# One fused attention, dense and routed-expert kernel: TensorE's dense loop unrolled, and the order of work changed where the dense part hands over to the experts

## The edit

TensorE's slots 15 to 191 become straight code with constant semaphore values; the other engines keep their loops. The second product of the last three slots, before of the last two, takes its `g_hi` matmuls before it waits for `g_lo`. The first expert tile is turned inside the last second product, after the `g_hi` matmuls of two of the three groups, and tile 1 is turned after the first half of tile 0's hidden product instead of before it. ScalarE's rounding of the second piece of w1 moves from before slot 46 to after the copy of tile 0. The last block gets a buffer of its own, `last_rows`, so that ScalarE's copy of it no longer waits for the scatters of the block before; these are issued ahead of slots 44, 45 and 46, with GpSimd's `g_lo` work between them, where they were issued in slots 44 and 45, two of them back to back. VectorE's wait for the last scatters moves up by one tile. The diff, without one hunk that only renames `yrow`:

```diff
--- before.py
+++ after.py
@@ -255,7 +255,13 @@
     q_normal = nc.alloc_sbuf_tensor_at("q_normal", [SP, UPB, R, 2 * HD], F32, offset=g_at)
 
     tail_ps = A, Bk, y_ps[1]
-    tail_yT = nc.alloc_sbuf_tensor_at("tail_yT", [P, GPB, D], F32, offset=g_at + 9216)
+    tail_yT = nc.alloc_sbuf_tensor_at("tail_yT", [P, GPB, D], F32, offset=g_at)
+    last_rows = nc.alloc_sbuf_tensor_at("last_rows", [P, GPB, ROW], F32, offset=y_at - 4 * GPB * ROW - 8)
+
+    def rows_of(j):
+
+        return last_rows if isinstance(j, int) and j == NBLK - 1 else yrow
+
 
     scratch = nc.dram_tensor("scratch", [ROWS, ROW], F32, kind="Internal").ap()
     q_d, k_d, v_d = (x.rearrange("b h s d -> (b h) s d") for x in (q, k, v))
@@ -515,9 +521,9 @@
         sp.wait_ge(first_known, 1)
         e0 = sp.value_load(e_first[0:1, 0:1], min_val=0, max_val=E - 1)
         load_w1(e0)
+        row0 = sp.value_load(e_row[0:1, 0:1], min_val=0, max_val=ROWS - KNOWN * P)
         sp.wait_ge(h_ready, NCH + PRIME)
         sp.wait_ge(rows_stored, 16 * GPB * (NBLK - 2))
-        row0 = sp.value_load(e_row[0:1, 0:1], min_val=0, max_val=ROWS - KNOWN * P)
         for j in range(KNOWN):
             sp.dma_start(xrow[:, j], scratch[ds(row0 + j * P, P), :]).then_inc(row_in[j], 16)
         load_w2(e0)
@@ -607,12 +613,15 @@
             c = s % FC1
             if isinstance(m, int) and m == 0 and s < FC1 and s % 2 == 0:
                 pe.wait_ge(wo_lo_done, s // 2 + 1)
-            if isinstance(m, int) and m * SUPER + s >= NCH - 2:
+            if isinstance(m, int) and m * SUPER + s >= NCH - 3:
                 pe.wait_ge(ghi_ready, done(m, s))
                 for g in range(GPB):
                     t = slice(g * P, (g + 1) * P)
                     mm(y_ps[g], g_hi[:, s % 3, t], wo_hi[:, c], start=False, stop=False)
                     mm(y_ps[g], g_hi[:, s % 3, t], wo_lo[:, c], start=False, stop=False)
+                    if m * SUPER + s == NCH - 1 and g == 1:
+                        pe.wait_ge(g_ready, done(m, s, -1))
+                        rows_T(0, 0)
                 pe.wait_ge(glo_ready, done(m, s))
                 for g in range(GPB):
                     t = slice(g * P, (g + 1) * P)
@@ -699,7 +708,7 @@
 
             pe.wait_ge(y_copied, j * 3 + (g + 4))
             for dc in range(DC):
-                last = nc.tensor.transpose(bank[:, dc * P:(dc + 1) * P], yrow[:, g, dc * P:(dc + 1) * P], ident[:])
+                last = nc.tensor.transpose(bank[:, dc * P:(dc + 1) * P], rows_of(j)[:, g, dc * P:(dc + 1) * P], ident[:])
             last.then_inc(yT_ready, 1)
 
         def tail_logits(j, g, bank, y_T):
@@ -772,12 +781,8 @@
                 last = nc.tensor.transpose(ps[:, 0, dc * P:(dc + 1) * P], xrow[:, j, dc * P:(dc + 1) * P], ident[:])
             last.then_inc(t_ready, 1)
 
-        def first_rows_T():
-
-            pe.wait_ge(g_ready, done(3, SUPER - 2))
-            rows_T(0, 0)
-
-        walk(pe, slot, {SUPER - 1: first_rows_T})
+        for c in range(FILL, NCH):
+            slot(c // SUPER, c % SUPER)
 
         def hidden(t, j, hf, w, e):
 
@@ -838,8 +843,8 @@
             return after
 
+        hidden(0, 0, 0, 0, 0)
         rows_T(1, 1)
-        hidden(0, 0, 0, 0, 0)
         for g in range(GPB):
             rows_turned(NBLK - 1, g, tail_ps[g])
         hidden(0, 0, 1, 0, 0)
@@ -962,10 +967,10 @@
 
             j = m * 3 + s // FC1
             act.wait_ge(l2_done, done(m, s))
-            if not isinstance(j, int) or j > 0:
+            if not isinstance(j, int) or 0 < j < NBLK - 1:
                 act.wait_ge(rows_stored, j * (16 * GPB))
             for g in range(GPB):
-                nc.scalar.copy(yrow[:, g, 0:D], y_ps[g]).then_inc(y_copied, 1)
+                nc.scalar.copy(rows_of(j)[:, g, 0:D], y_ps[g]).then_inc(y_copied, 1)
 
         def split_hi(what, i):
 
@@ -997,8 +1002,11 @@
             act.wait_ge(t_ready, t + 1)
             nc.scalar.copy(t_hi[:, j % 2], ps[:, 0].rearrange("p (c n) -> p c n", c=DC)).then_inc(thi_ready, 1)
 
-        walk(act, slot, {SUPER - 5: lambda: hi_of_first(0), SUPER - 2: lambda: hi_of_first(1),
-                         SUPER - 1: lambda: t_split(0, 0)})
+        def first_turned():
+            t_split(0, 0)
+            hi_of_first(1)
+
+        walk(act, slot, {SUPER - 5: lambda: hi_of_first(0), SUPER - 1: first_turned})
 
 
@@ -1232,8 +1240,8 @@
                 dve.wait_ge(p_exp, j + 1)
                 link(V.tensor_reduce(gsum[:], rt[:], axis=AX.X, op=ALU.add))
                 link(V.tensor_scalar_add(gsum[:], gsum[:], 1e-9))
-                V.reciprocal(yrow[:, :, GATE], gsum[:])
-                V.tensor_copy(yrow[:, :, DEST].bitcast(I32), rows[:, ds(j * GPB, GPB)])
+                V.reciprocal(rows_of(j)[:, :, GATE], gsum[:])
+                V.tensor_copy(rows_of(j)[:, :, DEST].bitcast(I32), rows[:, ds(j * GPB, GPB)])
 
                 dve.wait_ge(rank_ready, j + 1)
                 ranks = C[:, 0:GPB * E].rearrange("p (g e) -> p g e", g=GPB)
@@ -1241,6 +1249,8 @@
                 link(V.tensor_tensor(run[:], run[:], C[:, GPB * E:(GPB + 1) * E], ALU.add))
                 link(V.tensor_tensor(lgs[:], lgs[:], oneh[:], ALU.mult))
                 link(V.tensor_reduce(mx[:], lgs[:], axis=AX.X, op=ALU.add))
+                if isinstance(j, int) and j == NBLK - 1:
+                    dve.wait_ge(rows_stored, 16 * GPB * j)
                 V.tensor_copy(dest[:], mx[:]).then_inc(dest_ready, 1)
 
@@ -1507,13 +1517,13 @@
                 weights(t, T_SECOND, (2, 3))
 
         dve.wait_ge(tab_ready, 1)
+        dve.wait_ge(rows_stored, 16 * GPB * NBLK)
         h_split(1, 1)
         scaled(0, 0, None)
 
         t_split(3, 3)
         h_split(2, 2)
         weights(0, T_NEW, (0, 1))
-        dve.wait_ge(rows_stored, 16 * GPB * NBLK)
         scaled(1, 1, None)
 
         t_split(4, 0)
@@ -1573,22 +1583,16 @@
                 G.tensor_tensor(nrm[:], ss[:], half[:], ALU.pow).then_inc(nrm_ready, 1)
             elif what == "scatter":
 
+                if isinstance(j, int) and j == NBLK - 2:
+                    return
                 if g == 0:
                     pool.wait_ge(dest_ready, j + 1)
                     hold(pool)
-                if isinstance(j, int) and j == NBLK - 2:
-                    if g == 1:
-                        scatter(1)
-                        scatter(2)
-                    elif g == 0:
-                        scatter(0)
-                else:
-                    scatter(g)
-
-        def scatter(g):
+                scatter(j, g)
+
+        def scatter(j, g):
             G.indirect_dma_start(scratch, bass.IndirectOffsetOnAxis(ap=dest[:, g:g + 1].bitcast(U32), axis=0),
-                                 yrow[:, g], None).then_inc(rows_stored, 16)
-
+                                 rows_of(j)[:, g], None).then_inc(rows_stored, 16)
 
         def embeddings(i):
             pool.wait_ge(en_ss, 1)
@@ -1604,7 +1608,13 @@
             if at_:
                 route(*at_, route_part)
 
-        walk(pool, slot)
+        def first_rows_out():
+            pool.wait_ge(dest_ready, NBLK - 1)
+            hold(pool)
+            scatter(NBLK - 2, 0)
+
+        walk(pool, slot, {SUPER - 4: first_rows_out, SUPER - 3: lambda: scatter(NBLK - 2, 1),
+                          SUPER - 2: lambda: scatter(NBLK - 2, 2)})
         route_part("norms", NBLK - 1, 0)
         for g in range(GPB):
             route_part("scatter", NBLK - 1, g)
```

More of the change, by code:

```diff
@@ L1206, in route_part @@
                 for g in range(GPB):
-                    V.tensor_tensor_reduce(C[:, 0:D], yrow[:, g, 0:D], yrow[:, g, 0:D], 1.0, 0.0,
+                    V.tensor_tensor_reduce(C[:, 0:D], rows_of(j)[:, g, 0:D], rows_of(j)[:, g, 0:D], 1.0, 0.0,
                                            ALU.mult, ALU.add, accum_out=ss[:, g:g + 1]).then_inc(ss_ready, 1)
```

## What the kernel has to compute

```python
def _attn_ref(q, k, v) -> np.ndarray:          # q, k, v: (8, 8, 576, 64)
    q_s = q - np.max(q, axis=-1, keepdims=True)
    q_s = np.exp(q_s)
    q_s = q_s / (np.sum(q_s, axis=-1, keepdims=True) + 1e-09)
    k_s = k - np.max(k, axis=2, keepdims=True)
    k_s = np.exp(k_s)
    k_s = k_s / (np.sum(k_s, axis=2, keepdims=True) + 1e-09)
    kv = np.einsum('bhsd,bhse->bhde', k_s, v)
    return np.einsum('bhsd,bhde->bhse', q_s, kv).astype(np.float32)

def _moe_ref(x, w_in, w_out) -> np.ndarray:    # x: (4608, 512), w_in: (512, 2048)
    h = x @ w_in
    g = h - np.tanh(h)
    return (g @ w_out).astype(np.float32)

def _moe2_ref(x, expert_emb, tau, w1, w2) -> np.ndarray:   # 8 experts, w1: (8, 512, 1024)
    ...
    logits = xn @ en.T / tau                   # of normed rows and embeddings
    expert_idx = np.argmax(logits, axis=1)
    ...
    for e in range(E):
        mask = expert_idx == e
        if not mask.any():
            continue
        h = np.maximum(x[mask] @ w1[e], 0.0)
        out[mask] = gate_w[mask, None] * (h @ w2[e])
    return out.astype(np.float32)
```

## Baseline

| | |
|---|---|
| time, median of 3 | 1433.05 us (1432.52 to 1435.44) |
| profiled execution, its own time | 1435.76 us |
| its span | 1433.8 us |
| PE busy | 1411.8 us (98%) |
| DVE, ACT, POOL busy | 905.3, 767.2, 393.4 us |
| share of the chain that ended last | PE 94%, DVE 2%, issue 1%, POOL 1%, ACT 1% |
| instruction fetches, queues q8 and q14 | 131 packets, 1.59 MB |

### Its profile

How to read it: one execution, slowest core, us unless ns; L and a number is a source line. 1 busy time by engine, 2 the same in 40 slices (tenths; PEclk the granted TensorE clock), 3 DMA queues, 4 the chain that set the end, 5 groups by cost and what they waited for, 6 DMA issues and landing times.

```text
span 1433.8 us, 27060 instructions
## 1 busy us (share of the span) xinstructions
PE 1411.8 (98%) x8124; PEld 1218.9 (85%) x8125; DVE 905.3 (63%) x1761; ACT 767.2 (54%) x1574; POOL 393.4 (27%) x345
## 2 busy tenths in 40 slices
PE   7999999999999999999999999999999999999997
PEld 5888888888888888888888888888888888888886
DVE  7996888886688887578888666676323313342221
ACT  6876576766566575657676666663324223242221
POOL 4422343532243433325343323221000000001000
PEclk9999999999999999999999999999999999999999
DMA  9632022121012122002121002035411411501110
GB/s 233 179 75 65 2 72 50 50 50 50 1 48 51 52 46 51 24 1 73 30 68 26 23 1 82 0 104 170 164 44 43 155 44 33 168 29 51 44 35 33
DMA packets 132387, 90.32 MB, mean 63 GB/s; under 512 B 107160, under 2 KB 113048, under 8 KB 132128
## 3 DMA queue, kind: packets, MB, share of 16 engines
q1 hardware_dynamic: 126128, 69.49, 18.5%
q0 software_dynamic: 5840, 18.92, 3.4%
q10 hardware_dynamic: 288, 0.33, 0.1%
HBM read 69.80 MB, written 21.28 MB: 64 GB/s over the span
## 4 chain that ended last, share of the span: by engine, by line
PE 94%; DVE 2%; issue 1%; POOL 1%; ACT 1%; DMA 0%; SPq 0%; POOLq 0%; DVEq 0%; ACTq 0%
PE ps L586 28%; PE ps L587 28%; PE ps L588 28%; PE ps L803 2%; PE ps L680 2%; PE ps L772 1%; PE ps L702 1%; PE ps L686 1%; PE ps L691 1%; PE ps L722 1%; PE ps L672 0%; PE ps L643 0%; DMA q_sb<-q 0%; DVE wo_lo L1260 0%; DVE gs L1112 0%
## 5 line engine op out<-in xcount | busy, mean ns | idle before, releaser
L1550 POOL TENSOR_TENSOR g_lo<-gs,g_hi 128x384 fp32r<-128x384 f32 x191 | 195.0, 1021 | 568.2 <-ACT g_hi L908 568.0
L586 PE MATMUL ps<-x_hi,wi_hi 128*128 128x384 f32 x768 | 277.9, 362 | 1.2 <-issue 1.2
L587 PE MATMUL ps<-x_lo,wi_hi 128*128 128x384 f32 x768 | 260.0, 339 | 0.0
L588 PE MATMUL ps<-x_hi,wi_lo 128*128 128x384 f32 x768 | 259.9, 338 | 0.0
L896 ACT ACTIVATE usq<-ps 128x384 f32<-128x384 f32 x192 | 94.1, 490 | 287.1 <-PE ps L588 286.6
L586 PE MATMUL ps<-wo_hi,g_hi 128*128 128x512 f32 x570 | 225.7, 396 | 1.9 <-issue 1.9
L587 PE MATMUL ps<-wo_lo,g_hi 128*128 128x512 f32 x570 | 226.7, 398 | 0.0
L588 PE MATMUL ps<-wo_hi,g_lo 128*128 128x512 f32 x570 | 225.0, 395 | 0.0
L1109 DVE SCALAR_TENSOR_TENSOR gs<-gs,ps 128x384 f32<-128x384 f32 x192 | 105.9, 551 | 145.2 <-ACT gs L903 144.0
L1360 DVE TENSOR_TENSOR t_lo<-ps,t_hi 128x512 fp32r<-128x512 f32 x37 | 25.6, 691 | 242.6 <-ACT t_hi L998 238.2
L1112 DVE TENSOR_TENSOR gs<-gs,usq 128x384 f32<-128x384 f32 x192 | 171.6, 894 | 0.0
(11 more groups left out here) (225 smaller groups left out, 2700.0 us busy)
## 6 DMA issues: line engine op xcount, KB each, us to landing
w_raw<-w SPq DMA_DIRECT2D x10, 2048.0 KB
xrow<-scratch SPq DMA_DIRECT2D x36, 257.0 KB, 2.7
v_sb<-v SPq DMA_DIRECT2D x60, 144.0 KB, 3.4
k_sb<-k SPq DMA_DIRECT2D x56, 144.0 KB, 3.4
q_sb<-q SPq DMA_DIRECT2D x56, 144.0 KB, 3.2
in_raw<-w_in SPq DMA_DIRECT2D x8, 512.0 KB, 6.1
out_raw<-w_out SPq DMA_DIRECT2D x8, 512.0 KB, 5.8
scratch<-pad_d SPq DMA_DIRECT2D x8, 257.0 KB, 4.2
```

The source lines that it names most:

```text
L586: mm(out_, a_hi, b_hi, start=first, stop=False)
L587: mm(out_, a_hi, b_lo, start=False, stop=False)
L588: return mm(out_, a_lo, b_hi, start=False, stop=last)
L1550: G.tensor_tensor(g_lo[:, (s - 1) % 3], gs[:, (s - 1) % 2], g_hi[:, (s - 1) % 3].bitcast(F32), ALU.subtract).then_inc(glo_ready, 1)
```

## On the chip

The edit hardly moved the run time (-0.31%).

The changed kernel takes 1430.12 us (median, 1428.55 to 1431.44), against 1433.39 us for the kernel before in the same comparison (1431.55 to 1436.75). The medians are 3.3 us apart. The ratio worked out from all the runs is 0.9969, with a 95% interval of 0.9962 to 0.9976, which is 4.4 us less (3.4 to 5.4). Single runs of the kernel before spread over 5.2 us. A second comparison, further down, gave 0.9963 (0.9950 to 0.9975).

The account below looks back on a forecast made before the run. TensorE, busy 98% of the span, was taken to bound the kernel, so its standstills count. Loop -4.1, other engines' returns +0.4 and handover -0.5 gave -4.2 us: 1428.8 us, range 1426.3 to 1431.8.

Parts of the forecast that it names:

- The loop: TensorE's four issue stops at its dense loop's two returns vanish in straight code: -4.1 us.
- The other engines' returns: ScalarE, VectorE and GpSimd still branch in their loops, and TensorE now catches them at it: +0.4 us.
- The handover: Dense end to experts: the 0.63 us g_lo wait goes, last g_hi about 0.2 us sooner; gain 0.4 to 0.5 us.
- The rival: Straight code brings its own fetch stops, and TensorE meets other engines' returns: about 1437 us; slower given 0.06.

Follow-up runs that it names:

- second comparison: The unaltered changed kernel run again, beside the version with early g_hi and g_lo and an earlier choice of experts: 1429.86 us, ratio to the kernel before 0.9963.
- a third one: The changed kernel with TensorE's dense loop of 3 iterations back, starting at slot 17 instead of 16: 1439.14 us, one execution.
- two versions: The changed kernel with g_hi and g_lo of chunk 190 early: 1430.85 us; also with tile 0 turned sooner and experts chosen before a weight split: 1429.73 us.
- the straight program alone: The kernel before with only TensorE's slots 15 to 191 written out: 1430.13 us, ratio 0.9964.
- the four variants of the handover: The changed kernel with third scatter moved; early g_hi and g_lo; these plus earlier turning and choice; or last logits spread: 1430.21, 1430.85, 1429.73, 1430.44 us.
- the kernel in which only TensorE's dense loop was left: The changed kernel with TensorE's dense loop back from slot 17 and the other three engines' dense loops written out: 1434.86 us, one execution.
- the handover alone: The changed kernel with TensorE's dense loop put back, leaving the handover's changes: 1434.08 us, ratio 0.9993.
- one return: The changed kernel with TensorE's first 48 loop slots written out and the other 96 in a loop of two iterations: 1431.94 us, ratio 0.9977.
- the loops from slots 17 and 21: The changed kernel with TensorE's dense loop of 3 iterations back, starting at slot 17 or 21: 1439.14 and 1435.13 us, one execution each.
- the long expert body: The changed kernel with TensorE's expert loop as one straight iteration and two iterations of three times the body: 1433.63 us, one execution.

## Review

### Why the prediction was right

The main cause: TensorE's dense loop has 3073 instructions and two returns, and each return stopped TensorE twice while instructions were fetched; writing the loop out took 4.1 us off the dense part. With this alone the ratio to the kernel before was 0.9964 (0.9950 to 0.9978), with the whole change 0.9969 (0.9962 to 0.9976), and with everything but this 0.9993 (0.9984 to 1.0002).

- **The loop, forecast at -4.1 us.** Measured 4.09 us, from the first transpose of the expert embeddings in the startup to the last matmul of the dense part's last first product. Counting by the starts of matmuls, not by the 3.1 us of the idle column, was what made it come out so near: a matmul's listed end is later than the moment at which the next could start, so idle is listed too small, and the first step after a stop is slower as well.
- **The other engines' returns, set at +0.4 us.** Not there: 0.0 us. ScalarE does start late at its two returns (1.22 and 1.03 us after the last matmul of the product began, where 0.37 is usual), but TensorE computes two chunks ahead and never waits for it; the changed kernel has no wait at all between the startup and the last chunk.
- **The handover, forecast at -0.5 us.** Wrong: +0.1 us. The wait of 0.63 us for g_lo went, and a wait of 0.57 us for the last g_hi came. The forecast took it that the last chunk's chain wouldn't change, and gave its g_hi at 0.2 us sooner. But g_lo of the chunk before, which no longer stood behind the scatters on GpSimd, now ran at the same time as VectorE's product of the last chunk, which took 1.06 us instead of 0.55, and g_hi came 0.24 us later after the last first product than before, 4.59 us instead of 4.35. With g_lo moved away from the product it took 0.55 us again, and with both halves of the chunk before made earlier the handover took 11.02 us instead of 11.52.
- **The rival, new fetch stops in straight code (1437 us).** Straight code had none: no issue idle on TensorE in 842 us of it.
- **The sum.** -4.2 us was forecast; TensorE's work, from the embeddings' transpose to its last matmul, is 3.96 us shorter, and the time 4.4 us (3.4 to 5.4). The 0.4 us set for the other engines and the 0.5 us of the handover were both wrong, and they cancelled; that the sum came so near is in part luck.
- **What wasn't foreseen.** In the profiled executions the end of the program behind the last scatter took 4.54 us instead of 6.48 us, and that is why the spans differ by 5.5 us. So the time holds a part that no term of the forecast stood for. It follows an instruction fetch that holds back four packets of the last rows (below).

Still open: when a fetch begins, and with it what a return costs. One stop, 1.0 us, at a return in one placement; 1.9 and 2.2 us in the kernel before; 9.1 us for the two in a third one. In 16 of 18 stops TensorE started again 1.3 to 1.7 us after a 16 KB instruction packet had ended. That the second stop follows the end of a block of 256 instructions fits two kernels with the loop's start moved, one execution each: it went away with a move of 43 instructions and came one matmul later with a move of 253. That other engines' returns make a stop longer was shown by writing their loops out, which brought 9.1 us to 3.5.

### What to carry to other kernels

Look in the waits for an engine that stands on issue at regular distances: if they are the loop's period, the loop's returns cost, and here it was enough to unroll the loop of the one engine that had no slack. The packets of the instruction queues tell whether a body is fetched again or held. The short body didn't pay (695 instructions, six returns, no stop), long ones did (2057 and 3073), and moving a return against those of the other engines can double the price (9.1 us instead of 4.1), so measure it in place. When two waits follow each other at a handover, taking away the first is worth only what the second leaves: here two versions shortened the handover by 0.50 and 0.96 us, and each time a new wait of 1.3 or 1.4 us stood behind it, and the time was no better.

### What the runs showed that was not expected

- **A stop can cost more than its idle.** Behind idle of 2.15 us in the expert part, and of 2.70 and 2.89 us in the dense part, the granted clock fell and matmuls had steps of 0.42 us instead of 0.23; behind stops up to 1.6 us they didn't.
- **The end of the program takes longer in some programs.** From the start of the last scatter to the end of the span it was 4.5 to 4.7 us in eight profiles: two of the changed kernel, the straight program alone, the four variants of the handover, and the kernel in which only TensorE's dense loop was left. In the other six (the kernel before, the handover alone, one return, the loops from slots 17 and 21, and the long expert body) it was 5.7 to 6.6 us. What sets it can be read from the packets. In all six long ends a packet of 16384 bytes on the instruction queue q8 is under way while the last scatter's rows move; 60 of the 64 row packets start by 2.2 us after the scatter's start, and the last four one by one, the first of them within 0.03 us of the q8 packet's end (in the kernel before it ends at 3.20 us, and they start at 3.19, 3.61, 3.88 and 4.03 us). In all eight short ends no q8 packet is under way then, and the last row packet starts at 2.2 to 2.4 us. From the last small packet of the scatter to the end of the span it is 2.2 to 2.3 us in all fourteen. So an instruction fetch that meets the last rows costs 1.2 to 2.1 us here. No kernel was made to move that fetch alone; all fourteen profiles agree.
- **The row of thin matmuls (24 of 128x8) was followed by a fall of the granted clock in seven of the thirteen profiles that have them in a row,** whatever else had been changed; where nothing else was waited for, the expert part was 1.5 to 1.7 us longer with it (464.8 to 465.1 us against 463.3 and 463.4). What decides it stayed open.
